# First stage of a fused attention and MLP kernel: the key product on GpSimd, the turn of x ahead of the scores

**Trace summary.** The page is one execution under the profiler, slowest core; times in us unless marked ns, Lnnn a source line. Parts: engine busy times, 40 slices in busy tenths (PEclk is TensorE's granted clock), DMA queues, the critical chain, the costliest instruction groups (busy, mean ns, idle before and its releaser), DMA issues. The chain is left out here.

```text
span 705.1 us, 13107 instructions
## 1 busy us (share of the span) xinstructions
PE 692.4 (98%) x5507; PEld 662.8 (94%) x5507; DVE 408.2 (58%) x731; ACT 238.0 (34%) x436; POOL 82.6 (12%) x95
## 2 busy tenths in 40 slices
PE   8999999999999999999999999899999999999997
PEld 7988999999999999999999999799989999998996
DVE  7979946647556557656525232286563555656244
ACT  6556524315423315323204122173033205213210
POOL 1112000000000000000000212134032003203000
PEclk9999999999999999999999999999999999999999
DMA  8992122212113212110002300530030030000001
GB/s 250 292 278 60 59 66 68 75 55 90 55 56 91 65 42 90 56 40 35 1 1 79 112 34 1 185 118 1 34 101 1 1 125 11 1 34 34 0 1 68
DMA packets 28427, 48.83 MB, mean 69 GB/s; under 512 B 3040, under 2 KB 14528, under 8 KB 28368
## 3 DMA queue, kind: packets, MB, share of 16 engines
q1 hardware_dynamic: 25168, 43.27, 20.0%
q10 hardware_dynamic: 3200, 4.72, 1.9%
HBM read 38.54 MB, written 9.44 MB: 68 GB/s over the span
## 5 line engine op out<-in xcount | busy, mean ns | idle before, releaser
L47 PE MATMUL ps_m<-hid_h,w_h 128*128 128x384 f32 x288 | 98.4, 342 | 0.0
L47 PE MATMUL ps_m<-uT_h,w_h 128*128 128x384 f32 x288 | 97.9, 340 | 0.0
L49 PE MATMUL ps_m<-hid_h,w_l 128*128 128x384 f32 x288 | 96.4, 335 | 0.0
L49 PE MATMUL ps_m<-uT_h,w_l 128*128 128x384 f32 x288 | 96.4, 335 | 0.0
L48 PE MATMUL ps_m<-uT_l,w_h 128*128 128x384 f32 x288 | 96.3, 334 | 0.0
L48 PE MATMUL ps_m<-hid_l,w_h 128*128 128x384 f32 x288 | 96.2, 334 | 0.0
L518 DVE SCALAR_TENSOR_TENSOR hid_l<-ps_m,hid_h 128x384 fp32r<-128x384 f32 x96 | 52.7, 554 | 58.0 <-ACT hid_h L41 58.0
L41 ACT ACTIVATE hid_h<-ps_m 128x384 fp32r<-128x384 f32 x96 | 46.7, 491 | 100.5 <-PE ps_m L49 100.4
L47 PE MATMUL psum<-w_sgT_h,vn_h 128*128 128x384 f32 x192 | 64.1, 334 | 0.0
L48 PE MATMUL psum<-w_sgT_l,vn_h 128*128 128x384 f32 x192 | 64.1, 334 | 0.0
L49 PE MATMUL psum<-w_sgT_h,vn_l 128*128 128x384 f32 x192 | 64.1, 334 | 0.0
(11 more groups left out here) (155 smaller groups left out, 1431.3 us busy)
## 6 DMA issues: line engine op xcount, KB each, us to landing
fkq<-fkq_dram SPq DMA_DIRECT2D x71, 224.0 KB, 3.0
v<-v_rows_dram SPq DMA_DIRECT2D x24, 256.0 KB, 3.9
w_raw<-moe_w_ch_dram SPq DMA_DIRECT2D x8, 576.0 KB, 6.6
x_dram<-stage ACTq DMA_DIRECT2D x8, 576.0 KB, 3.0
out_dram<-o_sb SPq DMA_DIRECT2D x24, 192.0 KB, 1.9
x_a<-x_dram SPq DMA_DIRECT2D x2, 1152.0 KB, 6.5
w_sgT_raw<-moe_w_sgT_dram SPq DMA_DIRECT2D x6, 384.0 KB, 6.2
x_b<-x_dram SPq DMA_DIRECT2D x2, 1152.0 KB, 7.5
```

Of the source, the lines that this page charges most:

```text
L47: nc.tensor.matmul(out, lh, rh, start=start, stop=False)
L49: return nc.tensor.matmul(out, ll, rh, start=False, stop=stop)
```

**Timings so far.**

- median of 3 runs: 706.09 us (705.59 to 707.99)
- profiled execution: 706.82 us, span 705.1 us
- busy over the span: PE 98%, DVE 58%, ACT 34%, POOL 12%
- busy in 20 to 30 us: PE 10.00, DVE 9.39, ACT 5.20, POOL 0.71 us
- busy in 30 to 40 us: PE 10.00, DVE 9.67, ACT 7.45, POOL 2.73 us
- granted TensorE clock, 0 to 130 us: 1.00 in each 10 us
- TensorE's waits, 0 to 130 us: 2.0 us for constants at the start, 1.2 for a key product (chunk 7), 0.6 for x, 0.3 for the masked scores of chunk 0 (0.54 for their weight load)

**Reference program.**

```python
# gated linear attention: q, k, v, f_logit are (4, 8, 768, 48), float32
f = 1.0 / (1.0 + np.exp(-f_logit))
for t in range(S):
    state = f[:, :, t, :, None] * state + np.einsum('bhd,bhe->bhde', k[:, :, t], v[:, :, t])
    y[:, :, t] = np.einsum('bhd,bhde->bhe', q[:, :, t], state)
x = y.transpose(0, 2, 1, 3).reshape(B, S, H * D)            # 4 x 768 x 384
# first MLP: U is 768 x 32, V 32 x 768, w_ch1 384 x 1536, w_ch2 1536 x 384
h = x.transpose(0, 2, 1) @ U @ V
u = x + h.transpose(0, 2, 1)
x = u + np.maximum(u @ w_ch1, 0.0) @ w_ch2
# a second, gated MLP follows, which the change does not touch
```

**Modification.** GpSimd forms the key products of chunks 1 to 5, which VectorE formed; VectorE masks directly after the scan, and takes the low half of x ahead of the query product. In exchange VectorE subtracts the low half of U and the first half of V; GpSimd keeps the second half of V, now behind the scores of chunk 5. TensorE turns x of the chunk before ahead of the filling products and scores, not behind them, and ScalarE rounds it ahead of the logarithm.

```diff
--- before.py
+++ after.py
@@ -107,7 +107,7 @@
         x_hi, x_lo = sem("x_hi"), sem("x_lo")
         U_in, V_in = sem("U_in"), sem("V_in")
         w1_in, w2_in = [[sem(f"w{w}_in{i}") for i in range(4)] for w in (1, 2)]
-        w_hi, w_lo, piece_lo = sem("w_hi"), sem("w_lo"), sem("piece_lo")
+        w_hi, U_lo, V_lo, piece_lo = sem("w_hi"), sem("U_lo"), sem("V_lo"), sem("piece_lo")
         filled, hi_done, lo_done = sem("filled"), sem("hi_done"), sem("lo_done")
         x2_added, x2_done = sem("x2_added"), sem("x2_done")
         stage_free = later["stage_free"]
...
@@ -284,29 +281,25 @@
                 pool.wait_ge(decay_done, n + 1)
                 nc.gpsimd.tensor_copy(ends[:, n, :], fkq[:, n % RING, 0, :, P - 1]).then_inc(ends_done, 1)
 
-            def lo_of_U():
-                pool.wait_ge(w_hi, 1)
-                hi, lo = U_parts[:, :, :, 0, :], U_parts[:, :, :, 1, :]
-                nc.gpsimd.tensor_tensor(lo, U_raw_parts[:, :, :, 1, :], hi.bitcast(F32), ALU.subtract).then_inc(w_lo, 1)
-
-            def lo_of_V(half):
+            def grow_k(n):
+                k = fkq[:, n % RING, 1, :, :]
+                pool.wait_ge(scan_done, HP * (n + 1))
+                pool.wait_ge(k_in[n % RING], 16 * uses(n))
+                nc.gpsimd.tensor_tensor(k, k, growth[:, :, :], ALU.mult).then_inc(kd_done, 1)
+
+            def lo_of_V():
                 pool.wait_ge(w_hi, 2)
-                cols = slice(half * NT, (half + 1) * NT)
-                nc.gpsimd.tensor_tensor(Vs[1][:, cols], V_raws[1][:, cols], Vs[0][:, cols].bitcast(F32),
-                                        ALU.subtract).then_inc(w_lo, 1)
+                pool.wait_ge(scores_done, NC)
+                nc.gpsimd.tensor_tensor(Vs[1][:, NT:S], V_raws[1][:, NT:S], Vs[0][:, NT:S].bitcast(F32),
+                                        ALU.subtract).then_inc(V_lo, 1)
 
             constants()
             for n in range(CHUNKS):
                 ends_of(n)
-                if n == 3:
-                    pool.wait_ge(kd_done, 5)
-                    lo_of_U()
-                if n == 4:
-                    pool.wait_ge(kd_done, 6)
-                    lo_of_V(0)
-                if n == 5:
-                    pool.wait_ge(kd_done, 7)
-                    lo_of_V(1)
+                if n < NC - 1:
+                    grow_k(n + 1)
+                if n == NC - 1:
+                    lo_of_V()
             later["lo_of_weights"](pool)
             later["lo_of_x2"](pool)
 
@@ -405,10 +398,10 @@
                     if n:
                         keep_xT(n - 1)
                     rows_of_kd(n)
+                    if n:
+                        hi_of_x(n - 1)
                     seed(n + 1)
                     exp(n + 2)
-                    if n:
-                        hi_of_x(n - 1)
                     gate(n + 2)
                     if n == 2:
                         hi_of_U()
@@ -591,6 +584,16 @@
                 nc.vector.tensor_tensor(xs[1][:, n % NC, :], y_bank(n)[:, 0:C], xs[0][:, n % NC, :].bitcast(F32),
                                         ALU.subtract).then_inc(x_lo, 1)
 
+            def lo_of_U():
+                dve.wait_ge(w_hi, 1)
+                hi, lo = U_parts[:, :, :, 0, :], U_parts[:, :, :, 1, :]
+                nc.vector.tensor_tensor(lo, U_raw_parts[:, :, :, 1, :], hi.bitcast(F32), ALU.subtract).then_inc(U_lo, 1)
+
+            def lo_of_V():
+                dve.wait_ge(w_hi, 2)
+                nc.vector.tensor_tensor(Vs[1][:, 0:NT], V_raws[1][:, 0:NT], Vs[0][:, 0:NT].bitcast(F32),
+                                        ALU.subtract).then_inc(V_lo, 1)
+
             def lo_of_piece(i):
                 dve.wait_ge(w_hi, 3 + i)
                 raw, hi, lo = [(w1_piece if i < 4 else w2_piece)(w, i % 4)
@@ -616,12 +619,15 @@
                 decay_q(0)
                 for n in range(NC - 1):
                     scan(n + 1)
-                    grow_k(n + 1)
                     mask(n)
-                    decay_q(n + 1)
                     if n:
                         lo_of_x(n - 1)
+                    decay_q(n + 1)
                     update_state(n)
+                    if n == 3:
+                        lo_of_U()
+                    if n == 4:
+                        lo_of_V()
                 mask(NC - 1)
                 scan(NC)
                 grow_k(NC)
@@ -703,7 +709,7 @@
             def mix_x(b):
                 unless_first(pe, *emptied(b, G_MIX - 4))
                 if b == 0:
-                    pe.wait_ge(w_lo, U_LO)
+                    pe.wait_ge(U_lo, 1)
                 for n in range(NC):
                     pe.wait_ge(x_lo, b * NC + n + 1)
                     for i, part in enumerate(xs):
@@ -717,7 +723,7 @@
                 unless_first(pe, *emptied(b, group(item) - 4))
                 pe.wait_ge(*read(b, G_MIX))
                 if b == 0 and th == 0 and i == 0:
-                    pe.wait_ge(w_lo, V_LO)
+                    pe.wait_ge(V_lo, 2)
                 nc.tensor.matmul(out, mix[:, i * P:(i + 1) * P], Vs[0][:, th * NT:(th + 1) * NT],
                                  start=True, stop=False)
                 nc.tensor.matmul(out, mix[:, i * P:(i + 1) * P], Vs[1][:, th * NT:(th + 1) * NT],
@@ -845,10 +851,9 @@
                 turn_kd(0)
                 for n in range(NC):
                     if n:
+                        turn_x(n - 1)
                         fill_scores(n)
                     scores_of(n)
-                    if n:
-                        turn_x(n - 1)
                     fill_output(n)
                     output_of(n)
                     if n < NC - 1:
```

More of the change, by code:

```diff
@@ L201, in w2_piece @@
             return w[:, 3 * i:3 * i + 3, :]
-        U_LO, V_LO = 1, 3
         block = ctx.enter_context(nc.Block())
```

**Effect.** Run time stayed within half a per cent, up by 0.18%.

| | before | after |
|---|---|---|
| median, timed together, 20 runs each | 706.86 us | 708.0 us |
| ratio, 95% interval | | 1.0018 (1.001 to 1.0026) |
| span of the profiled execution | 705.1 us | 706.8 us |
| from the scores of chunk 0 to the turn of x of chunk 5 | 39.57 us | 40.69 us |
| distance of the outputs, chunks 1 to 5 | 6.97 us | 7.27 us |

The kernel became 0.18% slower by the ratio, which is 1.27 us of 706.86; the medians lie 1.14 us apart. The stage, read from one profiled execution of each kernel, lengthened by 1.12 us, which is nearly all of it. All ratios compare executions in the fast state; one execution at 1379.85 us, of the kernel in the first experiment, is left out.

The account below looks back on a forecast made before the run. TensorE was taken to bound the first stage: about 0.33 us more in each of chunks 1 to 5 (1.65 us), less 0.5 us in chunk 0, about 1.1 us longer, gave 707.2 us, range 705.5 to 708.8 us.

Parts of the forecast that it names:

- TensorE and not VectorE is the limit: First stage: TensorE runs without a gap for 6.97 us between outputs; VectorE waits 0.16 us for it in each chunk.
- The wait of the turn: Moved turn of x, chunks 1 to 5: TensorE idles 0.25 to 0.3 us more, waiting for ScalarE's copy of x.
- The filling products behind the scores: Behind the scores, chunks 1 to 5: the filling products barely cover the 1.22 us mask, perhaps 0.05 us more.
- The sum: First stage: about 0.33 us in each of chunks 1 to 5, 1.65 us, less 0.5 us: about 1.1 us longer.
- gain in chunk 0: Chunk 0, where TensorE waited 0.35 to 0.54 us for the masked scores: VectorE's slack saves about 0.5 us.
- The end of the stage: End of the first stage: the moved subtraction of V and the last x should about cancel.
- The other side: Chunks 1 to 5: filling products not the limit, 0.69 us saved in each, about 703.0 us; chance of faster 0.06.

Follow-up runs that it names:

- the first experiment: The changed kernel with the turn of x and ScalarE's rounding of x put back; ratio to the kernel before 1.0002 (0.9992 to 1.0013).

**Why the prediction was right.**

**The main cause.** The change made the kernel 0.18% slower because it moved the turn of x to a place where TensorE, the engine that sets the pace of the first stage, must wait for ScalarE's copy of x. The wait lengthened TensorE's row by 0.23 us in each of five chunks, and the filling products, which now follow the scores directly, by 0.10 us; the distance from one chunk to the next grew by 0.30 us in all, as the other filling products became 0.02 us shorter. Moving the turn alone (with ScalarE's rounding of x), VectorE and GpSimd as before, gave a ratio to the kernel before of 1.0018 (1.0008 to 1.0029), the same as the whole change; putting the turn back in the changed kernel gave 1.0002 (0.9992 to 1.0013). The distance from one chunk to the next was 7.27 us wherever the turn stood ahead of the scores, and 6.97 us wherever it stood behind them, all with 6 filling products.

**TensorE and not VectorE is the limit.** The prediction read this from VectorE's 0.16 us of waiting for TensorE's output in each chunk and from a TensorE row without gaps. It held: with the key product away and the turn put back, the distance stayed at 6.97 us. It also held that the margin was thin. With 3 in place of 6 filling products ahead of the scores the kernel before ran at 6.72 us a chunk, limited by VectorE; with the key products on GpSimd as well, and the turn and the low half of x where they stood before, at 6.30 in three chunks of four.

**The wait of the turn.** Forecast was 0.25 to 0.3 us of idle time per chunk, from the end of the copy against the time at which TensorE was free. The weight load of the turn waited 0.27 us, and from the start of the key turn to the start of the group behind it, it took 0.67 us and not 0.44: 0.23 us more.

**The filling products behind the scores.** Forecast was perhaps 0.05 us, because these six products would not quite cover VectorE's mask. The size was 0.10 us and the reason was wrong. In chunk 4 after the change the mask ended at 40.44 us and the outputs began at 40.64; where outputs did wait for the mask, in chunk 0 of the kernel before, they began 0.05 us behind it (11.89 and 11.94). It is the filling group itself that takes longer right behind the scores: 1.54 us from its start to the next group, against 1.44 behind the turn. Its weight loads, before and after, show where the time lies:

```profile
37.60 1.42 PEld L768 LDWEIGHTS ps_yu<-ident 128*128 128x128 f32 x12
```

```profile
39.10 1.42 PEld L774 LDWEIGHTS ps_yu<-ident 128*128 128x128 f32 x12
```

Behind the turn they began 0.11 us ahead of the group's products (37.60 and 37.71), behind the scores together with them (39.10 and 39.10). Why they begin no earlier behind the scores was not tested.

**The sum.** Five chunks at 0.33 us less 0.5 us in chunk 0 gave 1.1 us. The distances grew by 0.30 us, 1.53 us in all from the state products of chunk 0 to the last turn of x, and chunk 0 gained 0.41 us: from its scores to its state products it took 4.05 us before (8.90 to 12.95) and 3.64 after (9.58 to 13.22). The stage became 1.12 us longer. That the sum fits better than its parts is luck in part: 0.12 us too much in the five chunks and 0.09 us too much gain in chunk 0 nearly cancelled. The forecast of 707.2 us was this sum on a first median of 706.09 us; measured were 708.0 against 706.86. The end of the stage cancelled as forecast: from the last turn of x to the filling products of the mixing step it is 2.49 us in both kernels.

**The other side.** The danger named was that the filling products are not the limit and 0.69 us comes out of each chunk, for about 703.0 us (five times 0.69 us off 706.09 would be 702.6). With the turn put back, no chunk showed it.

**What to carry to other kernels.**

Two engines that look equally busy are told apart by which of them waits for the other; work taken from the one that waits only lengthens its wait. Before an operation is moved forward on the limiting engine, compare the time at which its input is ready with the time at which the engine gets there, since the difference is paid in every round. And a measured gain in one stage must be followed to the end of the program before it is counted.

**What the runs showed of the hardware.**

The end of the program moved by itself. From the end of VectorE's last operation to the end of the span it is 3.8 us in the four kernels with 6 filling products ahead of the scores (before, after and two variants), and 6.7, 7.0 and 7.3 us in the three variants with 3, which have 15 products less. VectorE's last row after the change (span 706.8 us):

```profile
702.43 0.56 DVE L1246 TENSOR_TENSOR o_sb<-o_sb,x_b_l 128x384 f32<-128x384 f32 x1
```

and in the kernel before with 3 filling products (span 705.8 us):

```profile
698.00 0.56 DVE L1241 TENSOR_TENSOR o_sb<-o_sb,x_b_l 128x384 f32<-128x384 f32 x1
```

The trace places the difference, in a row that the timeline leaves out because branches are not counted as busy: TensorE's last branch took 0.46 us in each of the four kernels, and 3.39, 3.71 and 3.93 us in the three. While a long branch stood, the instruction queue q8 moved a block of 16 KB (in the kernel before with 3 filling products the branch began at 701.56 and the block at 702.56 us); during the short branches it moved none. So a load of instructions fits, but no run isolates it, nor why the shorter program needs it there. The Trainium skill, "Runtime: NRT & Kernel Launch", section "Instruction fetch mechanics", says that instructions come in blocks and that a taken branch whose target is outside the blocks at hand must wait for a load; the block of 16 KB inside each long branch agrees, though it doesn't prove the cause.

GpSimd and VectorE disturbed each other only in some pairs of operations. GpSimd's copy of 112x4 elements took 0.19 us when VectorE stood and 0.71 us when it began beside VectorE's query product (13.64 to 14.33 us, both inputs in SBUF) after the change:

```profile
8.31 0.19 POOL L282 COPY ends<-fkq 112x4 f32<-112x4 f32 x1 [6.38 <-DVE fkq L553]
...
13.67 0.71 POOL L282 COPY ends<-fkq 112x4 f32<-112x4 f32 x1 [1.59 <-DVE fkq L553]
```

VectorE's subtraction for a piece of the first weights took 1.90 us beside GpSimd's subtraction of V before, and 1.35 us alone after. The mask, which has one input in PSUM and one in SBUF, took 1.22 us with GpSimd's key product beside it (chunk 4 after) and 1.22 with GpSimd standing (chunk 2 before). The Trainium skill, "SBUF — State Buffer", section "Who interferes with whom", says that a VectorE operation with two inputs in SBUF contends with a GpSimd operation that reads SBUF and that one with at most one such input, outside VectorE's two-port modes, does not; the trace agrees in these pairs.
